# First expert layer: products of the up projections regrouped by one level of Strassen's scheme

## The edit

For each step the operands of gate and value are seen as a 2 x 2 product: rows are gate and value, columns are the two halves of the model width, and the activations are quartered by model width and by token half. One level of Strassen's scheme (Winograd's form) gives the four results from seven products of two 128-deep matmul triples, 42 matmuls of 384 columns for 48. The operands are A11, A12, A22 (pieces of the weights), S1 to S4 (sums of them, made on GpSimd in four operations of 256 columns, `sums_a`), and seven activation operands (sums made on VectorE, in place in `xs`, once per block). Each weight operand is split into high and low: `high_a`, `high_S`, `high_b22` on ScalarE, `low_a`, `low_S`, `low_b22` on GpSimd. The results are formed partly by accumulation in PSUM and partly by VectorE adds from copies that ScalarE makes. A block now has two phases: the up products of all 12 steps with the hidden rows kept in SBUF, then the down projections of all 12. The high and low activation operands of one block (`BH`, `BL`) are made during the down phase of the block before. The diff below is cut to that layer; the left-out parts are buffers, semaphores, the placing of the first operands in attention units 10 to 15, and the queue of loads (now 512 KB for the up weights and 256 KB for the down weights, apart).

```diff
@@ -414,25 +463,56 @@
                 acc = ssum[:, b % 2, :]
                 nc.gpsimd.tensor_tensor(acc, acc, sq[:, h % 2, :], ALU.add).then_inc(s_ssum, 1)
-            def tails(q, k):
-                pool.wait_ge(s_xnH, q * KD + (k + 1))
-                nc.gpsimd.tensor_tensor(xnL[:, k, part(q)], xraw[:, k, part(q)], xnH[:, k, part(q)].bitcast(F32),
-                                        ALU.subtract).then_inc(s_xnL, 1)
-            UP, DOWN = (0, DUP, s_wHu, s_wLu), (DUP, W1COLS, s_wHd, s_wLd)
-            def split1(n, k, p, parts=(UP, DOWN)):
-                for c0, c1, s_h, s_l in parts:
-                    pool.wait_ge(s_h, n + (k + 1))
-                    nc.gpsimd.tensor_tensor(wL[:, p, c0:c1], wraw[:, p, c0:c1],
-                                            wH[:, p, c0:c1].bitcast(F32), ALU.subtract).then_inc(s_l, 1)
+            def low_b(blk, b):
+                pool.wait_ge(s_BH, blk * 7 + (b + 1))
+                src = t3[:] if b == T3 else x_part(blk, b)
+                nc.gpsimd.tensor_tensor(BL[:, b], src, BH[:, b].bitcast(F32), ALU.subtract).then_inc(s_BL, 1)
+            def sums_a(n):
+                if n >= N1:
+                    return
+                r = wraw[:, n % 2, :]
+                pool.wait_ge(s_wu[n % 2], 16 * (n // 2 + 1))
+                wait(pool, s_HS, n)
+                wait(pool, s_LS, n)
+                nc.gpsimd.tensor_tensor(s_ab[:, 0, :], r[:, 2 * HK:3 * HK], r[:, 3 * HK:4 * HK], ALU.add).then_inc(s_S, 1)
+                nc.gpsimd.tensor_tensor(s_ab[:, 2, :], r[:, 0:HK], r[:, 2 * HK:3 * HK], ALU.subtract).then_inc(s_S, 1)
+                pool.wait_ge(s_S, 4 * n + 1)
+                nc.gpsimd.tensor_tensor(s_ab[:, 1, :], s_ab[:, 0, :], r[:, 0:HK], ALU.subtract).then_inc(s_S, 1)
+                pool.wait_ge(s_S, 4 * n + 3)
+                nc.gpsimd.tensor_tensor(s_ab[:, 3, :], r[:, HK:2 * HK], s_ab[:, 1, :], ALU.subtract).then_inc(s_S, 1)
+            def low_a(n):
+                if n < N1:
+                    pool.wait_ge(s_Ha, n + 1)
+                    src = wraw[:, n % 2, 0:2 * HK].rearrange("p (o n) -> p o n", o=2)
+                    nc.gpsimd.tensor_tensor(AL[:, n % 2, A11:A12 + 1, :], src, AH[:, n % 2, A11:A12 + 1, :].bitcast(F32),
+                                            ALU.subtract).then_inc(s_La, 1)
+            def low_S(n):
+                if n < N1:
+                    pool.wait_ge(s_HS, n + 1)
+                    nc.gpsimd.tensor_tensor(AL[:, n % 2, S1:S4 + 1, :], s_ab[:], AH[:, n % 2, S1:S4 + 1, :].bitcast(F32),
+                                            ALU.subtract).then_inc(s_LS, 1)
+            def low_b22(n):
+                if n < N1:
+                    pool.wait_ge(s_Hb, n + 1)
+                    nc.gpsimd.tensor_tensor(AL[:, n % 2, A22, :], wraw[:, n % 2, 3 * HK:4 * HK],
+                                            AH[:, n % 2, A22, :].bitcast(F32), ALU.subtract).then_inc(s_Lb, 1)
+            def low_down(n):
+                if n < N1:
+                    pool.wait_ge(s_dH, n + 1)
+                    nc.gpsimd.tensor_tensor(dL[:, n % 2, :], wraw[:, n % 2, UPC:W1COLS], dH[:, n % 2, :].bitcast(F32),
+                                            ALU.subtract).then_inc(s_dL, 1)
             pool.wait_ge(s_decay[0], 16)
             spread_decay(0)
...
-                    tails(b, k)
-            split1(0, 0, 0, (DOWN,))
-            split1(0, 1, 1)
-            TAILS = {3: ((2, 0), (2, 1)), 4: ((2, 2), (2, 3)), 5: ((3, 0), (3, 1)), 6: ((3, 2), (3, 3)),
-                     8: ((4, 0), (4, 1)), 9: ((4, 2), (4, 3))}
-            for n in range(2, F1 + 1):
-                split1(0, n, n % 2)
-                for b, k in TAILS.get(n, ()):
-                    tails(b, k)
-            with pool.Fori(F1 // 2, BLOCKS * F1 // 2 - 1) as i:
-                split1(i * 2, 1, 1)
-                split1(i * 2, 2, 0)
-            split1(BLOCKS * F1 - 1, 0, 1)
+                    low_b22(0)
+                    sums_a(1)
+                if u == 14:
+                    low_b(0, B22)
+                    low_a(1)
+                if u == 15:
+                    low_b(0, T1)
+            low_b(0, T2)
+            low_S(1)
+            low_b(0, T3)
+            low_b22(1)
+            low_b(0, NT4)
+            for blk in range(BLOCKS):
+                n0 = blk * F1
+                for f in range(F1):
+                    sums_a(n0 + f + 2)
+                    low_a(n0 + f + 2)
+                    low_S(n0 + f + 2)
+                    low_b22(n0 + f + 2)
+                    if f >= F1 - 2:
+                        low_down(n0 + f - F1 + 2)
+                for f in range(F1):
+                    if f < F1 - 2:
+                        low_down(n0 + f + 2)
+                    if blk + 1 < BLOCKS and f < 7:
+                        low_b(blk + 1, f)
             pool.wait_ge(s_y, TILES - 2)
...
@@ -635,35 +762,73 @@
                 lag(u)
-            def hidden(n, a):
-                dve.wait_ge(s_sig, n + 1)
-                dve.wait_ge(s_val, n + 1)
-                V.tensor_tensor(hv[:, a, :], sig[:, a, :], banks[:, 7, 0:HALF], ALU.mult).then_inc(s_hv, 1)
-                dve.wait_ge(s_hv, n + 1)
-                V.tensor_tensor(hid[:, a, :], hv[:, a, :], banks[:, 6, 0:HALF], ALU.mult).then_inc(s_hid, 1)
-                dve.wait_ge(s_hidH, n + 1)
-                V.tensor_tensor(hidL[:, a, :], hid[:, a, :], hidH[:, a, :].bitcast(F32),
+            def hidden(n, more=()):
+                x, f = banks[:, X[n % 2]:X[n % 2] + 1, 0:HALF], n % F1
+                dve.wait_ge(s_m1, n + 1)
+                dve.wait_ge(s_yc, n + 1)
+                wait(dve, s_hv0, n)
+                V.tensor_tensor(g0[:], x, p_y[:], ALU.add).then_inc(s_g0, 1)
+                dve.wait_ge(s_m6, n + 1)
+                dve.wait_ge(s_zc, n + 1)
+                wait(dve, s_hv1, n)
+                V.tensor_tensor(g1[:], x, p_z[:], ALU.add).then_inc(s_g1, 1)
+                dve.wait_ge(s_sig0, n + 1)
+                wait(dve, s_h0, n)
+                V.tensor_tensor(hv[:, 0:1, :], g0[:], sig[:, 0:1, :], ALU.mult).then_inc(s_hv0, 1)
+                dve.wait_ge(s_sig1, n + 1)
+                wait(dve, s_h1, n)
+                V.tensor_tensor(hv[:, 1:2, :], g1[:], sig[:, 1:2, :], ALU.mult).then_inc(s_hv1, 1)
+                dve.wait_ge(s_m7, n + 1)
+                dve.wait_ge(s_m5c, n + 1)
+                V.tensor_tensor(v1[:], x, p_m5[:], ALU.add).then_inc(s_v1, 1)
+                dve.wait_ge(s_v1, n + 1)
+                dve.wait_ge(s_hv1, n + 1)
+                V.tensor_tensor(hid[:, f:f + 1, HALF:BLOCK], hv[:, 1:2, :], v1[:], ALU.mult).then_inc(s_h1, 1)
+                for task in more[0:1]:
+                    task()
+                dve.wait_ge(s_m4, n + 1)
+                dve.wait_ge(s_hv0, n + 1)
+                V.tensor_tensor(hid[:, f:f + 1, 0:HALF], hv[:, 0:1, :], x, ALU.mult).then_inc(s_h0, 1)
+                for task in more[1:]:
+                    task()
+            def low_hidden(m):
+                n, a = m // 2, m % 2
+                dve.wait_ge(s_hidH, m + 1)
+                V.tensor_tensor(hidL[:, a, :], hid[:, n % F1, a * HALF:(a + 1) * HALF], hidH[:, a, :].bitcast(F32),
                                 ALU.subtract).then_inc(s_hidL, 1)
-            for i in range(2 * F1):
...
+            LATER = ([norm_task(2, k) for k in range(1, KD)] + [norm_task(3, k) for k in range(KD)] + [root_task(3, i) for i in range(3)]
+                     + [norm_task(4, k) for k in range(KD)] + [norm_task(5, k) for k in range(KD)])
+            for blk in range(BLOCKS):
+                n0 = blk * F1
+                for f in range(F1):
+                    hidden(n0 + f, LATER[2 * f:2 * f + 2] if blk == 0 else ())
+                low_hidden(2 * n0)
+                low_hidden(2 * n0 + 1)
+                for f in range(F1):
+                    if blk + 1 < BLOCKS and f == 0:
+                        sums_b(blk + 1, T3)
+                        sums_b(blk + 1, T1)
+                    if blk + 1 < BLOCKS and f == 4:
+                        sums_b(blk + 1, T2)
+                        sums_b(blk + 1, NT4)
+                    if f < F1 - 1:
+                        low_hidden(2 * (n0 + f + 1))
+                        low_hidden(2 * (n0 + f + 1) + 1)
             dve.wait_ge(s_down, BLOCKS * 2 * F1)
             for j in (1, 2):
-                V.tensor_copy(y_sb[:, TILES - TPH + j, :], banks[:, TPH + j, :]).then_inc(s_ylast, 1)
+                V.tensor_copy(y_sb[:, TILES - TPH + j, :], banks[:, DOWN[1][j], :]).then_inc(s_ylast, 1)
             for g in range(GRPS):
                 dve.wait_ge(s_tr, g * TPH + 2)
...
+            def high_a(n):
+                if n < N1:
+                    act.wait_ge(s_wu[n % 2], 16 * (n // 2 + 1))
+                    wait(act, s_m1, n - 1)
+                    S.activation(AH[:, n % 2, A11:A12 + 1, :], wraw[:, n % 2, 0:2 * HK].rearrange("p (o n) -> p o n", o=2),
```

(260 more changed lines are left out.)

221 lines of the change are left out of this document (125 added, 96 removed).

## What the kernel has to compute

```python
rms = np.sqrt(np.mean(x * x, axis=-1, keepdims=True) + 1e-06)
xn = x / rms * rms_g                      # 2304 tokens x 512
g = xn @ w_gate                           # 512 x 1536
silu = g * (1.0 / (1.0 + np.exp(-g)))
val = xn @ w_val                          # 512 x 1536
return (silu * val @ w_out)               # 1536 x 512
```

## The kernel as it stood

| what | value |
|---|---|
| time, median of 3 runs | 860.54 us (859.77 to 862.17) |
| profiled execution: time, and its span | 862.96 us, span 861.3 us |
| PE busy | 823.5 us (96%), 5269 matmuls |
| DVE busy | 331.8 us (39%) |
| ACT busy | 333.6 us (39%) |
| POOL busy | 284.8 us (33%) |
| mean granted clock | 0.989 |
| chain that ended last, PE's share | 85% |
| the three up lines (L1135 to L1137) in that chain | 16% each, shared with the second expert layer |
| the three down lines (L1165 to L1167) in that chain | 6% each |

### One profiled run, no edit

How to read it: one execution, slowest core, us unless ns; L and a number is a source line. 1 busy time by engine, 2 the same in 40 slices (tenths; PEclk the granted TensorE clock), 3 DMA queues, 4 the chain that set the end, 5 groups by cost and what they waited for, 6 DMA issues and landing times.

```text
span 861.3 us, 14605 instructions
## 1 busy us (share of the span) xinstructions
PE 823.5 (96%) x5269; PEld 740.1 (86%) x5269; DVE 331.8 (39%) x602; ACT 333.6 (39%) x624; POOL 284.8 (33%) x239
## 2 busy tenths in 40 slices
PE   6998999999999999999999999969799999999995
PEld 5887899999999999999999999738688888888884
DVE  2477233332232222223222222363355455455452
ACT  2566333323242222324222232623445545445443
POOL 2569244644223232322322232065221221221221
PEclk9999999999999999999999999989899999999998
DMA  8983211211221122322122130336365455554553
GB/s 303 301 298 115 74 41 69 73 65 45 74 74 42 69 73 70 113 74 74 38 73 73 63 127 1 126 61 106 118 186 157 159 178 164 163 179 156 176 170 100
DMA packets 43160, 99.45 MB, mean 115 GB/s; under 512 B 6913, under 2 KB 8067, under 8 KB 43110
## 3 DMA queue, kind: packets, MB, share of 16 engines
q1 hardware_dynamic: 37750, 87.39, 31.7%
q0 software_dynamic: 4944, 10.96, 4.4%
q10 hardware_dynamic: 432, 0.63, 0.2%
HBM read 89.50 MB, written 10.40 MB: 116 GB/s over the span
## 4 chain that ended last, share of the span: by engine, by line
PE 85%; POOL 4%; DMA 3%; issue 3%; ACT 2%; SPq 1%; DVE 0%; POOLq 0%; ACTq 0%; DVEq 0%
PE banks L1135 16%; PE banks L1137 16%; PE banks L1136 16%; PE banks L1167 6%; PE banks L1165 6%; PE banks L1166 6%; PE banks L1310 5%; PE banks L1309 5%; PE banks L1311 5%; DMA qt<-q_t 2%; POOL slot_table L490 1%; PE banks L1282 1%; DMA slot_table<-rec,slot_i 1%; PE banks L1100 1%; PE banks L1205 1%
## 5 line engine op out<-in xcount | busy, mean ns | idle before, releaser
L428 POOL TENSOR_TENSOR wL<-wraw,wH 128x1024 fp32r<-128x1024 f32 x72 | 137.6, 1912 | 294.1 <-ACT wH L890 176.3
L1135 PE MATMUL banks<-xnH,wH 128*128 128x384 f32 x576 | 194.4, 337 | 1.4 <-DVE hid L644 1.4
L1137 PE MATMUL banks<-xnH,wL 128*128 128x384 f32 x576 | 194.3, 337 | 0.0
L1136 PE MATMUL banks<-xnL,wH 128*128 128x384 f32 x576 | 194.0, 337 | 0.0
L642 DVE TENSOR_TENSOR hv<-sig,banks 128x384 f32<-128x384 f32 x72 | 39.9, 554 | 281.6 <-PE banks L1137 281.6
L879 ACT ACTIVATE hidH<-hid 128x384 fp32r<-128x384 f32 x72 | 37.8, 525 | 205.7 <-DVE hid L644 205.7
L1135 PEld LDWEIGHTS banks<-xnH,wH 128*128 128x128 f32 x576 | 108.1, 188 | 4.9 <-issue 1.7
L1136 PEld LDWEIGHTS banks<-xnL,wH 128*128 128x128 f32 x576 | 108.1, 188 | 3.2
L1137 PEld LDWEIGHTS banks<-xnH,wL 128*128 128x128 f32 x576 | 108.0, 188 | 0.0
L1167 PE MATMUL banks<-wH,hidL 128*128 128x512 f32 x216 | 85.6, 396 | 0.0
L1165 PE MATMUL banks<-wH,hidH 128*128 128x512 f32 x216 | 85.0, 394 | 0.5 <-DVE hidL L646 0.5
(11 more groups left out here) (154 smaller groups left out, 1201.9 us busy)
## 6 DMA issues: line engine op xcount, KB each, us to landing
wraw<-w_moe SPq DMA_DIRECT2D x132, 256.0 KB, 3.5
wraw<-w_moe SPq DMA_DIRECT2D x36, 768.0 KB, 4.3
vr<-v_rows SPq DMA_DIRECT2D x15, 320.0 KB, 5.0
qt<-q_t SPq DMA_DIRECT2D x16, 288.0 KB, 5.4
y_rows<-y_sb SPq DMA_DIRECT2D x6, 768.0 KB, 6.7
kt<-k_t SPq DMA_DIRECT2D x15, 288.0 KB, 4.1
kr<-k_rows SPq DMA_DIRECT2D x16, 256.0 KB, 3.3
mask<-c_mask SPq DMA_DIRECT2D x4, 160.0 KB, 5.8
```

Of the source, the lines that this page charges most:

```text
L428: nc.gpsimd.tensor_tensor(wL[:, p, c0:c1], wraw[:, p, c0:c1], wH[:, p, c0:c1].bitcast(F32), ALU.subtract).then_inc(s_l, 1)
L1135: mm(out_ap, wh, xh, start=first, stop=False)
L1136: mm(out_ap, wh, xl, start=False, stop=False)
L1137: return mm(out_ap, wl, xh, start=False, stop=last)
```

## A guess before measuring

The prediction took TensorE to bound the first expert layer before, and GpSimd probably not to feed it after the change. Its terms, -37 + 25 + 9 + 8 = +5 us, gave 865.5 us, range 846 to 886.

## Timing with the edit

The edit cost 3.9% of the run time.

The changed kernel took 893.54 us (median of 8 runs, 892.51 to 896.39) against 860.34 us (median of 8, 857.44 to 862.17): a ratio of 1.0393, 95% interval 1.0375 to 1.0412, so slower by 33 us. The profiled execution took 893.38 us with a span of 891.7 us, 30.4 us over the span before.

What follows compares the result with a forecast made beforehand.

Steps and rivals of the forecast that it cites:

- Slower was given the larger chance: Whole program: chances 0.55 slower, 0.36 faster by over 0.3%, 0.09 within.
- The saving in matmuls: Up steps of the first expert layer: 42 matmuls for 48, 216 fewer over 36 steps, about 37 us less.
- the sum's term for GpSimd's pace: Up phases: GpSimd fails to feed TensorE, losing 12 us in each of the first two blocks, 25 in all.
- The last block was put at nothing: Last block: GpSimd makes only ten sets and stays near TensorE's pace, so no loss was counted.
- The 8.1 us: GpSimd's set per up step: 7.5 us of bare work, about 8.1 with waits between dependent sums and VectorE's traffic.
- the condition named for an end at about 851 us: GpSimd's set takes no more than its bare 7.5 us; the first two blocks then lose 5 us each, not 12.
- The 9 us for these: Phase changes: hidden split before the first down product, evacuation before the next block, about 3 us each, 9 in all.
- The 8 us for the end of the attention: End of the attention, GpSimd already full: about 5 us more work before the last unit, 3 us after it.

## Afterwards

### Why the prediction was wrong

**What held.** Slower was given the larger chance, and it is slower. The saving in matmuls was rightly read: 216 fewer at 0.17 us each, 37 us, with TensorE's cadence at 0.17 and 0.23 us. It was also right that GpSimd, at about 8.1 us a step against 7.3 of TensorE, would pace the up phase of block 1: its longest instruction recurs there every 8.1 us (313.41, 321.48, 329.56), and the phase took 102.1 us against 87 of matmuls. Without the 3.8 us of waiting at its end that is 11 us, and 12 were foretold.

**The main cause.** VectorE's instructions with both inputs in SBUF and GpSimd's instructions do not run together: each waits until the other's has ended, up to 2.7 us for a multiplication of 0.55. The change gives every up step three such multiplications on VectorE, between the additions that TensorE and ScalarE wait for, and raises GpSimd's busy time from 284.8 to 502.5 us. With the two sigmoids of a step put into PSUM, so that each multiplication has one input there, and width, count and order kept, all three multiplications took 0.54 to 0.56 us; in the changed kernel two of them took 1.0 and 1.1 us on average in block 1, and the third 0.6 there and 1.4 in block 0. GpSimd's sum fell from 1.03 to 0.74, the up phases of the three blocks from 126.1, 102.1 and 96.8 us to 114.4, 92.9 and 90.7, and the program from 893.5 to 867.1 us. That is 26.4 of the 33.2 us of loss. The same two up phases, 92.9 and 90.7 us, came out when the multiplications were made one column wide. When instead GpSimd's four sums of a step were, which takes away more than a quarter of its work, they were 95.1 and 93.7 us: it was not the amount of GpSimd's work alone.

**What failed.** The time came out at 893.5 us, above a range that ended at 886. The step that failed is the sum's term for GpSimd's pace: 25 us, 12 in each of the first two blocks and nothing in the last. Over their 87 us of matmuls the three up phases lose 39, 15 and 10 us. Taking off 4.7, 3.8 and 1.2 us of waiting at their ends, which the sum had in another term, 34, 11 and 8 us are left, 54 for the 25. Three things were wrong in it.

- Block 0 was taken to be like block 1, and lost 23 us more; the paragraph on block 0 has the reasons.
- The last block was put at nothing because ten sets of weights at 8.1 us fit into its 87.5. But GpSimd reaches the long low part of its first set only 8.8 us into the phase, when a weight buffer is free; the other nine follow every 8.1 us, 73.0 in all, and 15.1 us of up products remain after the last: 96.8 us.
- The 8.1 us were right for another reason than was given. They were put together from 7.5 us of bare work and 0.6 of waits and of VectorE's traffic. With the multiplications no longer held, GpSimd's cycle in block 1 is 7.3 us, the same as TensorE's 42 matmuls; the other 0.8 us a step were the hold-up. So the condition named for an end at about 851 us, a set of no more than 7.5 us, was then met in blocks 1 and 2, and the program still took 867.1.

**Block 0.** Its up phase took 24 us more than block 1's. Half of that, 12.4 us, is lag: GpSimd makes the activations' last low parts first and reaches the third step's weights that much later in the phase. The other 11.6 us are slower steps, 9.3 us each and not 8.2. In them GpSimd is not what sets the pace, for it is itself idle 10.5 us before its longest instructions; TensorE's longest wait, 13.7 us in all, is for VectorE's first addition of a step. In front of it VectorE has normalisations of later tokens, which are also of the kind that waits for GpSimd: made one column wide, each still took 0.87 us on average, for 1.32 at full width, and the phase fell by 3.1 us only; left out, it fell by 8.4. What the lag costs was not measured by taking it away.

**The turns of the phases.** The 9 us for these counted only the waits at the turn, and these were 4.7, 3.8 and 1.2 us. But the first two down phases also took 55.8 and 55.6 us against 49.0 in the last block, 13 us that the sum had at nothing. GpSimd's long low parts for the next block hold VectorE's low part of the hidden rows (0.56 us in every instance before, up to 2.2 now): one column wide, they gave back 3.0 and 3.4 us. Of the 3 to 4 us left in each phase, some 2 to 3 are the clock's, which fell at the turn, so that 13 and 10 matmuls of 512 columns started 0.43 us apart and not 0.23. The rest was not traced.

**The other terms.** The 8 us for the end of the attention show as 2.2 us before the first up product; GpSimd's work after it is part of block 0's lag. And TensorE's starts came a little closer than before: 0.173 and 0.227 us apart in a full stream, against 0.176 and 0.233 on average in the layer before. Over the layer that is some 8 us that no term had, an estimate from these four distances.

**Why the layer still gains nothing.** Even with the hold-ups of the multiplications gone the program takes 867.1 us, 0.85% over the kernel before. Its layer takes 459.6 us against 455.5: block 0's up phase is still 27 us over its matmuls, the first two down phases 7 us each over the last.

### What to carry to other kernels

Before work is put on GpSimd beside VectorE, look for VectorE instructions with both inputs in SBUF: in the stretch where both engines are busy, allow for each of them a wait until the running GpSimd instruction ends, whatever its own width. Where one of the inputs is made by another engine anyway, let it be written to a free PSUM bank; here that alone gave back 26 us without taking an instruction away. And where a saving in matmuls is paid for in elementwise work, compare per step and per block the engine that is to feed TensorE with the shortened step, first steps and shared tasks included, and not the average share of busy time, which was only 56% for GpSimd, the engine that set the pace in two of the three blocks.

### What was unexpected of the hardware

Where the two engines meet, a one-column instruction costs far more than its work: the late normalisations took 0.87 us on average at one column, against 1.32 at 192 to 576 columns, and a one-column multiplication that met nothing took 0.16 us. The profile counts this wait as busy time of the instruction that waits: 2.71 us stand there for a multiplication that takes 0.56 when nothing holds it.

The waits cost a second time through TensorE's clock. Over the whole layer before, the granted clock was 1.00. In the changed kernel it fell in some of the stalls, as at the turn of block 0 (windows of the changed kernel: stretch, its length, busy time of each engine, granted clock, DMA):

```profile
212.00:216.50 4.50, 0.21 (x1) 0.25 (x2) 2.10 (x3) 2.71 (x5) 4.50 (x4) 0.73 0.00 0
216.50:221.00 4.50, 4.50 (x11) 3.54 (x12) 3.54 (x3) 0.44 (x1) 1.77 (x2) 0.52 0.56 170
221.00:226.00 5.00, 5.00 (x23) 4.13 (x22) 1.66 (x3) 2.40 (x5) 2.01 (x2) 1.00 0.03 7
```

TensorE did next to nothing in the first of these, had a clock of 0.52, near the lower of its two levels (1.2 GHz of 2.4), while it worked through the second, and the full one in the third. Its timeline in the second:

```profile
217.70 0.63 PE L1437 MATMUL banks<-dH,hidH 128*128 128x512 f32 x1
218.13 0.63 PE L1438 MATMUL banks<-dL,hidH 128*128 128x512 f32 x1
```

The 512-column matmuls started 0.43 us apart and not 0.23, for some ten of them: about 2 us at this turn, and again so at 374 us, where the clock was 0.81 over 10 us. There it had fallen before the turn, in a stall of 1.6 us that ended at 368.18: the last up products behind it started 0.32 us apart and not 0.17. The Trainium skill, TensorE: Matmul & The Clock Gate, section "HAM oscillation — how this bites in real kernels", describes this pattern, a clock that falls after idle time and makes the work after it slower; the rows agree as far as one stall and what followed it.
